# TensorE multiplies constants during its pauses in the routing of two mixture-of-experts layers

### Which function is being tuned?

```python
x = attention(q, k, v)                       # window 128, 4 sink tokens
# MoE 1
logits = x @ w_gate + modality_bias[modality_id]
e_idx = np.argmax(logits, axis=1)
gate_w = softmax(logits)[np.arange(N), e_idx]
for e in range(E):
    mask = e_idx == e
    out[mask] = gate_w[mask, None] * (np.maximum(x[mask] @ w1[e], 0.0) @ w2[e])
# MoE 2, on the rows of MoE 1
cap = N // E
for idx in np.argsort(-(x @ w_gate).flatten()):
    tok, e = idx // E, idx % E
    if assigned[tok] >= 0 or counts[e] >= cap:
        continue
    assigned[tok] = e
    counts[e] += 1
for e in range(E):
    out[assigned == e] = np.maximum(x[assigned == e] @ w1[e], 0.0) @ w2[e]
```

### Which lines change?

TensorE gets a function that multiplies constant tiles (`ones` by `strides`, 128x128 by 128x512, bfloat16) into a PSUM bank that nobody reads at that time. It is called at fixed places of TensorE's program, ahead of its waits. Nothing waits for these products, and they signal nothing.

```diff
+            def idle_products(n):
+                for _ in range(n):
+                    pe.matmul(bank[3][:, 0:4 * P], ones[:], strides[:, 0:4].rearrange("p s r -> p (s r)"), start=True,
+                              stop=True)
+
...
+            idle_products(24)
             pe.wait_ge(move_ready, 1)
             move_slots(r_ps, slice(0, 3)).then_inc(moved_ready, 1)
             pe.wait_ge(gates_ready, 1)
...
+            idle_products(14)
             pe.wait_ge(gathered, 16)
             transpose_rows(x_ps, x_rows, xp_ready)
+            idle_products(3)
             pe.wait_ge(order_ready, 1)
             used = used_experts(pe)
...
             for step in range(STEPS):
                 if step != PUT:
+                    idle_products(20 if step == 0 else 4 if step in (2, 4, 7, 9, 11, 13, 14) else 0)
                     route(0, step, False)
+            idle_products(6)
             for step in range(STEPS):
 
+                if step < STEPS - 2:
+                    idle_products(4 if step in (2, 4, 7, 9, 11) else 0)
                 if step == STEPS - 2:
                     transpose_in(0, 0)
                     transpose_in(0, 1)
                 if step == STEPS - 1:
                     transpose_in(0, 2)
                 route(1, step, False)
+                if step == STEPS - 1:
+                    idle_products(8)
```

### What did one profiled run look like?

One profiled execution on the slowest core, in us unless ns is written; L12 is line 12 of the kernel. 1 busy time (PEld: TensorE's weight loads), 2 busy tenths in 40 slices (PEclk: granted clock), 3 DMA queues, 4 the chain that ended last, 5 costly groups with the idle time before them and its releaser, 6 DMA issues.

```text
span 1024.9 us, 21391 instructions
## 1 busy us (share of the span) xinstructions
PE 928.1 (91%) x6490; PEld 812.7 (79%) x6491; DVE 581.3 (57%) x1916; ACT 418.4 (41%) x756; POOL 521.9 (51%) x522
## 2 busy tenths in 40 slices
PE   4999999999479999999999994348999999999997
PEld 3999999999468888877888873238888888888996
DVE  2466667676655555566556666776556565554210
ACT  2466666666243333353333351023353443533531
POOL 7566666665053222225322235046696866966761
PEclk9699999999669999999999997558999999999999
DMA  9466666664173111115111111043533335334410
GB/s 212 104 159 157 170 160 152 163 163 106 33 260 123 51 41 41 41 41 195 51 41 41 41 41 36 23 174 111 188 124 113 123 114 203 125 114 165 168 38 31
DMA packets 76802, 113.74 MB, mean 111 GB/s; under 512 B 31648, under 2 KB 44064, under 8 KB 76768
## 3 DMA queue, kind: packets, MB, share of 16 engines
q1 hardware_dynamic: 67632, 86.18, 28.8%
q0 software_dynamic: 9136, 27.12, 7.6%
HBM read 93.50 MB, written 19.78 MB: 111 GB/s over the span
## 4 chain that ended last, share of the span: by engine, by line
PE 81%; DMA 5%; POOL 4%; issue 4%; DVE 3%; SPq 1%; POOLq 1%; DVEq 1%; ACT 1%; ACTq 0%
PE ps_bank L1003 5%; PE ps_bank L1019 5%; PE ps_bank L751 4%; PE ps_bank L740 4%; PE ps_bank L873 4%; PE ps_bank L1021 4%; PE ps_bank L875 4%; PE ps_bank L874 4%; PE ps_bank L1020 4%; PE ps_bank L1005 4%; PE ps_bank L1004 4%; PE ps_bank L855 4%; PE ps_bank L853 4%; PE ps_bank L854 4%; PE ps_bank L768 4%
## 5 line engine op out<-in xcount | busy, mean ns | idle before, releaser
L1059 ACT ACTIVATE sb_probs<-sb_masked,sb_neg_max 128x260 f32<-128x260 f32 (+1 forms) x192 | 90.7, 493 | 58.9 <-DVE sb_neg_max L1255 49.4
L1480 DVE CUSTOM_DVE_ANT_0 sb_own_products<-ps_bank,sb_wg_rows 128x512 f32<-128x512 f32 x108 | 70.0, 686 | 70.2 <-ACT ps_bank L1129 67.3
L615 POOL TENSOR_TENSOR sb_w2l<-sb_w_raw,sb_w2h 128x1024 fp32r<-128x1024 f32 x44 | 104.8, 2399 | 5.1 <-ACT sb_w2h L1106 2.5
L667 POOL TENSOR_TENSOR sb_w1l<-sb_w_raw,sb_w1h 128x1024 fp32r<-128x1024 f32 x32 | 75.7, 2391 | 42.9 <-ACT sb_w1h L1101 42.7
L1255 DVE CUSTOM_DVE_ANT_0 sb_masked<-ps_bank,sb_mask 128x260 f32<-128x260 f32 (+1 forms) x192 | 75.0, 400 | 38.5 <-PE ps_bank L740 34.4
L1003 PE MATMUL ps_bank<-sb_xh,sb_w1h 128*128 128x384 f32 x256 | 91.8, 359 | 0.5 <-DVE sb_xl L1539 0.5
L853 PE MATMUL ps_bank<-sb_w1h,sb_xh 128*128 128x512 f32 x208 | 85.4, 410 | 5.0 <-DVE sb_w1l L1460 3.2
L1004 PE MATMUL ps_bank<-sb_xl,sb_w1h 128*128 128x384 f32 x256 | 86.9, 340 | 0.0
L1005 PE MATMUL ps_bank<-sb_xh,sb_w1l 128*128 128x384 f32 x256 | 86.9, 339 | 0.0
L873 PE MATMUL ps_bank<-sb_w2h,sb_hh 128*128 128x512 f32 x208 | 85.9, 413 | 0.3 <-POOL sb_w2l L615 0.3
L855 PE MATMUL ps_bank<-sb_w1h,sb_xl 128*128 128x512 f32 x208 | 82.1, 395 | 0.0
(11 more groups left out here) (307 smaller groups left out, 2515.2 us busy)
## 6 DMA issues: line engine op xcount, KB each, us to landing
sb_w_raw<-w1b SPq DMA_DIRECT2D x8, 2048.0 KB, 8.7
sb_w_raw<-w2b SPq DMA_DIRECT2D x8, 2048.0 KB, 11.3
sb_q_raw<-qT SPq DMA_DIRECT2D x64, 192.0 KB, 3.6
sb_k_raw<-kT SPq DMA_DIRECT2D x64, 192.0 KB, 3.7
sb_v<-v_tiles SPq DMA_DIRECT2D x32, 192.0 KB
x_rows<-sb_x_pair SPq DMA_DIRECT2D x16, 384.0 KB, 3.7
sb_w_raw<-w1a SPq DMA_DIRECT2D x3, 2048.0 KB, 9.1
sb_w_raw<-w2a SPq DMA_DIRECT2D x3, 2048.0 KB, 10.0
```

### What were the times without the change?

| what | value |
|---|---|
| median of 3 runs | 1024.81 us (1019.86 to 1026.6) |
| profiled execution | 1026.66 us, span 1024.9 us |
| TensorE (PE) busy | 928.1 us, 91% of the span |
| VectorE (DVE) busy | 581.3 us, 57% |
| GpSimd (POOL) busy | 521.9 us, 51% |
| ScalarE (ACT) busy | 418.4 us, 41% |

### Faster or slower?

About level: a run takes 0.42% more time than it did.

The changed kernel takes 1027.61 us (median of 10 runs, 1024.16 to 1031.83) against 1025.12 us for the kernel before (10 runs, 1019.86 to 1027.32). The ratio is 1.0042, with a 95% interval of 1.0021 to 1.0062: about 4 us slower (the medians lie 2.5 us apart), where 5 us faster was forecast. The profiled execution of the changed kernel took 1024.16 us, span 1022.4 us, the lowest of its runs; a comparison of the two traces must therefore go stage by stage.

The account below looks back on a forecast made before the run. TensorE was taken to answer VectorE in short turns at half clock, not to limit by its amount of work. Gains 2.1 + 0.7 + 0.5 + 1.2 + 0.8 = 5.3 us gave 1019.5 us, range 1014.5 to 1025.5.

Parts of the forecast that it names:

- the clock rise after the first tries of round 0: Second routing, round 0: first tries about 0.6 us later, later ones at the upper level about 0.3 us earlier; 0.5 us gained.
- The strongest way to the other side: Lone rounds: clock stays low, five tries lose 0.6 us each, experts delayed 2.9 us, no first-routing gain; 1031 us.
- The slot moves of the first routing: First routing: 24 added products raise the clock, 48 moves need about half of 8.52 us; 2.1 us off the path.
- the halving: First routing: at the raised clock the 48 slot moves need about half of their 8.52 us.
- The first expert products: After the first routing: 14 added products bridge most of the gather's wait, speeding transposes and first expert products; 0.7 us counted.
- The transposes of round 1 and the start of the experts: Second routing, round 1: transposes lose about 1.2 us; first expert products 2.1 us, less 1.3 us for overrun, counted 0.8.

### Why the forecast of 5 us faster was wrong

**The main cause.** The groups of four products ahead of the counts of the lone rounds ran at the lower clock, 1.89 us each, in pauses of about 1.07 us (one of 1.33 us), and each count started with no idle time right behind its group. (A lone round is one of the first two rounds of MoE 2's routing; each of its six tries is a count of takers and a sum on TensorE, with VectorE's steps between.) In round 0 that lengthened five tries by 0.27 to 0.48 us, 2.15 us together. The end of round 0 releases the loads of the first expert's weights, so everything behind it moved: with the groups of round 0 alone, the first load started 2.14 us later behind the first count. With those groups alone in the kernel before, round 0 took 23.71 instead of 21.57 us and the kernel 1.0030 times as long (1.0007 to 1.0054). Without them, all other added products in place, it took 1.0006 times as long (0.9985 to 1.0028). With two products per pause, which fit, round 0 took 21.56 us. In the traces, from the ranking of MoE 1's tokens to the end of the span, the kernel before took 753.79 us, the changed kernel 757.06 us and the changed kernel without those groups 753.66 us.

In round 1 the same groups cost less. The last sum of its tries came 1.87 us later (24.07 instead of 22.20 us behind the ranking of round 0's chosen tokens), but TensorE then waits for the gathered rows of the first expert, and that wait shrank from 1.83 to 0.31 us; 0.45 us was left at the ranking of round 1.

**The step that failed there.** The prediction let the clock rise after the first tries of round 0, so that the later ones would each gain 0.3 us. It did not rise: TensorE was busy for 20.20 of 24 us of round 0, and the granted clock was 0.50 (1.2 GHz) throughout. With eight products per pause it went to 1.00 (2.4 GHz) some 10 us into the round, but then the groups took 1.90 us, and round 0 lasted 26.20 us. The gain was also over-sized: the 24 products of a count, queued behind a group, took 0.96 us at the lower and 0.76 us at the upper level, 0.20 us apart. The strongest way to the other side that the prediction named is what happened: the clock stays low, five tries of round 0 and the first expert are delayed, and the first routing gains nothing. Its price, 1031 us, was too high: it put a try's delay at 0.6 us, and it is 0.43 us on average (2.15 / 5); it put the delay of the first expert at 2.9 us, and it is 1.54 us, of which 0.45 us is left once the clock is up.

The Trainium skill, "TensorE: Matmul & The Clock Gate", section "What's actually happening", says that the clock is set by "how busy the PE has been recently" and has two states. The two levels agree with the records, 0.50 and 1.00; the busy time of a profile alone did not tell which one would be granted: 20.20 us of 24 went with 0.50, and 9.11 us of 12 with 1.00.

**The slot moves of the first routing, 2.1 us forecast, 0 measured.** The prediction let 24 added products raise the clock ahead of the 48 products that move slots, and halved the moves' time. In the changed kernel the clock did rise ahead of them, and it fell to 0.50 within the first 2 us of the moves. But a clock that holds would not have helped: they took 8.52 us in the kernel before at the lower level, and 8.47 us with 32 instead of 24 products ahead of them, when the clock was at 1.00 for the first six. Their weight loads take 148 ns at either level, so the clock is not what limits them. The step that failed is the halving, a cost that no row had shown to follow the clock. What does limit them was not tried. A comparison in the kernel before points at how the weights lie in memory: with the moves' weights, 24 elements apart in memory, a load takes 149 ns, while the slots of MoE 2, with weights of the same 128x128 bfloat16 shape in one piece, load in 104 ns and need 0.80 us for 24 products where the moves need half of 8.52 us. In the rows of the kernel before (duration ns min/median/max, first and last start us):

```profile
L828 PEld LDWEIGHTS ps_bank<-sb_moved,sb_hot_row x48: 147/149/180, 279.8 to 287.8; 128*128 128x128 bf16 x48
...
L933 PEld LDWEIGHTS ps_bank<-sb_moved,sb_hot_row x24: 103/104/118, 677.4 to 678.0; 128*128 128x128 bf16 x24
```

The two also differ in their moving columns, 96 and 6. The Trainium skill, "SBUF — State Buffer", section "Door 1: The DMA port swizzle", states 16-byte cachelines and a penalty for each access that crosses to a new one; neighbouring weights of the moves are 48 bytes apart. The rows agree in direction, 149 against 104 ns, and no run here isolates it.

**The first expert products, 0.7 us forecast, 0 left.** The prediction let 14 added products bridge most of the wait for the first gather, so that the first products of MoE 1 run at the upper level. This part worked where it was aimed: the products of 512 columns took 0.39 us nearly from the start, where the first ones of before took 0.63 us. But the third gather of rows reached TensorE 45.57 us behind the ranking of MoE 1's tokens (45.48 us before); on the chain that ended last, in both kernels, GpSimd issues it behind its own work on the weights; TensorE came early and waited 0.88 us for a copy and 0.98 us for the gather. By the first count of the second routing nothing was left: 370.86 against 370.70 us, and 370.01 to 371.36 us over all five traces with these products.

**The transposes of round 1 and the start of the experts, 2.0 us forecast.** The prediction counted 1.2 us for transposes at the upper level and 0.8 us for the experts' first products, with eight added products ahead of them at the upper level too. The transposes stayed at the lower level, 1.97 us for eight as before. The eight products took 2.81 us and put the first expert product 2.31 instead of 0.77 us behind round 1's last ranking, and the clock was at 0.50 again when the experts began. Up to the first count of round 2, five traces with the eight took about 1.1 us longer on the mean than three without.

**The sum.** The 5.3 us that were forecast as gained and the 3.3 us that the stages of the two traces lost lie 8.6 us apart, and no single term explains the miss: 3.0 us are the first routing, 2.7 us the tries of round 0, and 2.9 us round 1 and the start of the experts. The 3.3 us lie within the runs' interval of 2.2 to 6.4 us.

### What carries over to other kernels?

Filler work on an in-order engine must fit the pause at the clock at which it will actually run: compare its length at the lower level (here 1.89 us) with the idle time in front of the next real instruction (1.07 us), because an overrun lands on the path while the clock may not rise. Here a count started 0.68 us later; begun later it took 0.96 instead of 1.19 us, and its try ended 0.45 us later. Before pricing a higher clock, check that the instructions it should speed up depend on it: compare the duration of a product and of its weight load in stretches at both levels. A stage that ends by a transfer or by another engine's order takes any gain in front of it as waiting time, so look for the next wait before counting it.

### What was not expected of the hardware?

Forty-eight products with 96 moving columns took 8.47 us while the granted clock was 1.00 for most of them, and 8.52 us at 0.50. And TensorE, with 20.20 us of busy time in 24.00 us of records, was granted 0.50 all through a lone round; with eight products per pause the same round was granted 0.50 for its first 10 us (9.12 us busy) and then 1.00 for 12 us (9.11 us busy). What decides between the two levels these runs do not tell.
